# Transposes of the identity in TensorE's waits, in the ramp and in the router's end of an attention and mixture-of-experts kernel

## What was changed

A helper issues a number of transposes of the constant identity matrix, each 128x128 float32, into a PSUM bank that nothing else uses at that moment. It is called before most of the waits of the ramp (18, 24, 8, three times 4, 30, 8, 8, 6 and 8 transposes) and of the router's end (6, 16, 6, 14, 38, 22, 8 and 14). The results are never read, and no semaphore is changed.

```diff
+            def keep_busy(count, bank):
+                for _ in range(count):
+                    nc.tensor.transpose(bank[:, 0:P], ident[:], ident[:])
 ...
             def out_turn(h):
 ...
                 nc.tensor.matmul(ps_w[1][:, 1, 0:D], ones[:], vsum[h % 2][:], start=True, stop=True)
+                if h == NH - 1:
+                    keep_busy(6, ps_s[:, 1, :])
                 pe.wait_ge(o_saved, h + 1)
 ...
             def turn_x(gr):
                 b, c = gr // KC, gr % KC
+                if gr == NH // 2 - 1:
+                    keep_busy(16, ps_s[:, 1, :])
                 pe.wait_ge(x_ready, 2 * (gr + 1))
 ...
             def logits(gr):
+                if gr == NH // 2 - 1:
+                    keep_busy(6, ps_s[:, 1, :])
                 pe.wait_ge(xr_in, gr + 1)
 ...
             def first_maxima():
+                keep_busy(24, ps_o[:, 0, :])
                 mask_turn(0)
+                keep_busy(8, ps_o[:, 0, :])
                 pe.wait_ge(qmask_in, 1)
                 pe.wait_ge(kmask_in, 1)
                 for j in range(T):
                     if j == 3:
                         similarities(1)
                     if j >= 3:
+                        keep_busy(4, ps_w[1][:, 1, :])
                         pe.wait_ge(max_taken, j - 2)
                     maxima(0, j)
+                keep_busy(30, ps_w[1][:, 1, :])
 ...
                 if now:
                     cap_turn(i)
+                if i == 0:
+                    keep_busy(8, ps_w[1][:, 1, :])
 ...
                 if i == 0:
+                    keep_busy(8, ps_w[1][:, 1, :])
                     scores(i, 1)
                     products(i, 0)
                     mask_turn(n)
                     scores(i, 2)
+                    keep_busy(6, ps_w[0][:, 1, :])
 ...
                 if turn_n:
+                    if i == 0:
+                        keep_busy(8, ps_w[1][:, 1, :])
                     pe.wait_ge(max_taken, T * n + 1)
                     maxima(n, 1)
 ...
             pe.wait_ge(consts, 1)
+            keep_busy(18, ps_o[:, 0, :])
             for i in range(-2, NH + 1):
                 iteration(i)
 
+            keep_busy(14, ps_s[:, 1, :])
             pe.wait_ge(hot_done, 1)
             nc.tensor.matmul(ps_o[:, 0, 0:E], below[:], hot_sum[:], start=True, stop=True)
             nc.tensor.matmul(ps_o[:, 0, E:2 * E], ones[:], hot_sum[:], start=True, stop=True).then_inc(rank_done, 1)
+            keep_busy(38, ps_s[:, 1, :])
             for tt in range(NTT):
                 pe.wait_ge(lane_done, tt + 2)
 ...
             ins.then_inc(tok_full, 1)
+            keep_busy(22, ps_s[:, 1, :])
             pe.wait_ge(gate_ready, 1)
 ...
+            keep_busy(8, ps_s[:, 0, :])
             turn_block(1)
+            keep_busy(14, ps_s[:, 0, :])
             over_blocks(pe, block_pe)
```

## The computation

```python
q_assign = argmax(q_n . c_n); k_assign = argmax(k_n . c_n)      # q_n, k_n, c_n normalised
scores = where(q_assign == k_assign, scale * q @ k.T, -1e9)
attn_out = softmax(scores) @ v
x = attn_out as (1536, 512)
logits = x @ w_gate; e = argmax(logits); gate = softmax(logits)[e]
y = gate * (relu(x @ w1[e]) @ w2[e])
h = y @ w_in; out = (h * tanh(softplus(h))) @ w_out
```

## Baseline

| what | value |
|---|---|
| time, median of 3 runs | 886.05 us (883.79 to 886.52) |
| the profiled execution: its own time, and its span | 886.49 us, 884.4 us |
| busy share of TensorE, VectorE, ScalarE, GpSimd | 91%, 66%, 38%, 40% |
| TensorE busy in 11-22, 22-33, 33-44 us of the span | 5.38, 5.99, 8.67 us |
| the same, 80-265 us (attention) | 181.02 of 185.00 us |
| TensorE's waits in 0-120 us, longest first | 7.5 us for the centroids, 4.7 for a load, 3.9 for nat_v, 2.8 for natm |
| TensorE's waits in 290-380 us, longest first | 4.1 us for the lane tiles, 2.1 for the gates, 2.1 for the last x, 2.0 for hot_sum |
| wait for split weights at 396-401 us | 5.5 us |

### One profiled run, no edit

One profiled execution on the slowest core, in us unless ns is written; L12 is line 12 of the kernel. 1 busy time (PEld: TensorE's weight loads), 2 busy tenths in 40 slices (PEclk: granted clock), 3 DMA queues, 4 the chain that ended last, 5 costly groups with the idle time before them and its releaser, 6 DMA issues. The chain is left out here.

```text
span 884.4 us, 11801 instructions
## 1 busy us (share of the span) xinstructions
PE 801.5 (91%) x4001; PEld 648.2 (73%) x4002; DVE 581.5 (66%) x1076; ACT 334.8 (38%) x499; POOL 357.6 (40%) x281
## 2 busy tenths in 40 slices
PE   2699999999899995996999999958889999999994
PEld 2577777776677764774888888857778988988993
DVE  5566767777676626363555655548888778778774
ACT  1134343333243331223223333045545554554542
POOL 2332367546371001948556665134432322422323
PEclk9989999999899995896999999979999999999998
DMA  6222245333221004657567756461000000000000
GB/s 168 77 53 72 79 117 141 88 96 95 80 63 36 19 1 142 228 200 253 197 209 225 235 203 192 142 209 53 1 1 1 37 1 1 36 1 1 36 1 36
DMA packets 51421, 84.57 MB, mean 96 GB/s; under 512 B 17008, under 2 KB 23152, under 8 KB 51376
## 3 DMA queue, kind: packets, MB, share of 16 engines
q1 hardware_dynamic: 33200, 37.26, 14.5%
q10 hardware_dynamic: 15696, 38.61, 13.7%
q0 software_dynamic: 2480, 8.13, 2.5%
HBM read 59.59 MB, written 10.49 MB: 79 GB/s over the span
## 5 line engine op out<-in xcount | busy, mean ns | idle before, releaser
L584 POOL TENSOR_TENSOR w_lo<-stage,w_hi 128x1024 fp32r<-128x1024 f32 x56 | 132.8, 2396 | 96.3 <-ACT w_hi L722 91.1
L621 POOL TENSOR_TENSOR g_lo<-t_g,g_hi 128x384 fp32r<-128x384 f32 x64 | 65.3, 1020 | 196.7 <-ACT g_hi L765 196.7
L1183 PE MATMUL ps_o<-probs,v 128*65 128x384 f32 x384 | 143.7, 497 | 0.0
L722 ACT CAST w_hi<-stage 128x1024 fp32r<-128x1024 f32 x72 | 74.6, 1047 | 171.6 <-POOL w_lo L584 89.2
L673 ACT ACTIVATE probs<-ps_s 128x768 f32<-128x768 f32 x96 | 77.9, 811 | 138.4 <-PE ps_s L1172 138.4
L875 DVE TENSOR_REDUCE row_max<-ps_w 128x1 f32<-128x768 f32 x92 | 86.6, 955 | 51.6 <-PE ps_w L1228 51.5
L1446 PE MATMUL ps_in<-x_hi,w_hi 128*128 128x384 f32 x256 | 87.0, 340 | 1.5 <-DVE x_lo L1093 1.5
L1463 PE MATMUL ps_acc<-w_hi,g_hi 128*128 128x512 f32 x192 | 77.6, 404 | 11.2 <-ACT g_hi L765 8.5
L1446 PE MATMUL ps_in<-x_lo,w_hi 128*128 128x384 f32 x256 | 86.8, 339 | 0.0
L1446 PE MATMUL ps_in<-x_hi,w_lo 128*128 128x384 f32 x256 | 86.4, 338 | 0.0
L1183 PEld LDWEIGHTS ps_o<-probs,v 128*65 128x65 f32 x384 | 51.3, 139 | 40.1 <-issue 37.1
(11 more groups left out here) (206 smaller groups left out, 1722.0 us busy)
## 6 DMA issues: line engine op xcount, KB each, us to landing
stage<-in_moe_w_dram ACTq DMA_DIRECT2D x56, 512.0 KB, 3.9
zkq<-in_kq_dram SPq DMA_DIRECT2D x16, 384.0 KB, 3.4
q<-k SPq DMA_DIRECT2D x32, 192.0 KB, 3.3
x_in<-xb SPq DMA_DIRECT2D x17, 256.0 KB, 3.9
y_rows<-y_sb SPq DMA_DIRECT2D x16, 256.5 KB, 2.9
stage<-in_moe_w_dram SPq DMA_DIRECT2D x8, 512.0 KB, 4.5
stage<-in_moe_w_in_dram ACTq DMA_DIRECT2D x8, 512.0 KB, 4.9
stage<-in_moe_w_out_dram ACTq DMA_DIRECT2D x8, 512.0 KB, 4.1
```

The lines of the kernel that those rows point to most:

```text
L584: nc.gpsimd.tensor_tensor(w_lo[par][:, c, :], stage[:, c % STAGES, :], w_hi[par][:, c, :].bitcast(F32), ALU.subtract).then_inc(w_ready, 1)
L621: nc.gpsimd.tensor_tensor(g_lo[s % 2][:], t_g[:], g_hi[s % 2][:].bitcast(F32), ALU.subtract).then_inc(g_ready, 1)
L722: nc.scalar.copy(w_hi[par][:, c, :], stage[:, c % STAGES, :]).then_inc(w_hi_done, 1)
L1183: ins = nc.tensor.matmul(ps_o[0:D + 1, a, 0:HALF], v1[h % 3][:, j, 0:D + 1], probs[j % 2][:, a * HALF:(a + 1) * HALF], start=(j == 0), sto ...
```

## On the chip

The kernel now needs 1.4% less time.

The changed kernel takes 872.70 us (median of 4 runs, 870.95 to 875.87) against 886.21 us before: ratio 0.9857, interval 0.9824 to 0.9891. It is faster by 13.5 us, 1.4%. The profiled execution is the fastest of the four (870.95 us, span 868.9 us), and the one profiled before (886.49 us) lies near the top of its range, so the gain of 15.5 us between the two is some 2 us above the median's.

What follows compares the result with a forecast made beforehand. Where the change acts, the prediction took TensorE to wait for VectorE and ScalarE chains, then work at half speed; attention behind the ramp is bound by TensorE. Sum: 886 - 7 (ramp) - 6.5 (router's end), about 873 us; range 865 to 898 us.

Steps and rivals of the forecast that it cites:

- the router's term: Router's end: 16.6 us of TensorE work loses half, 8.3 us; after deductions for VectorE's pace and overrunning fillers, 6.5 us gained.
- the ramp's term: Ramp: about 20 us of work at half speed, halving saves 10 us, of which an estimated 7 us on the path.
- Do transposes hold the clock?: Waits of the ramp and router's end: transposes filling them hold the clock up, so half-speed work there takes half the time.
- The price of a transpose: Added transposes: 0.11 us each back to back at full clock, so 38, 4.1 us, fill the 4.10 us wait before lane matmuls.
- the rival: Ramp and router's end: transposes don't hold the clock, outlast waits by some 20 us; about 904 us, chance about 0.26.
- 1.3 us for the lane tiles: Router's end: about 1.3 us of the 8.3 us is paced by VectorE, which makes the lane tiles, so not gained.
- 0.5 us for transposes that overrun: Router's end: some 0.5 us of the 8.3 us goes to filler transposes that outlast their waits.
- the wait for split weights behind the first expert: Behind the first expert: gather and GpSimd's weight splits move along with the router's result, but this wait may keep one or two us.

## Review

### Why the prediction was right

The main cause of the 13.5 us (886.21 to 872.70 us, ratio 0.9857, 0.9824 to 0.9891): the transposes keep TensorE at the full clock through waits in which it fell to half before, so that the work behind each wait runs at up to twice the rate. In the ramp (the first iterations of attention) the same four products took 2.80 us before and 1.48 us after. The transposes shorten no wait of their own accord: with the 38 ahead of the lane matmuls left out, these came no later behind the matmuls before them (4.46 against 4.47 us). The prediction said this and gave 873 us. That its sum meets the median to within 0.3 us is in part luck: the router's term was 1 us too large, and the ramp's term, an estimate, stands against gains from 6.8 to 9.8 us. Point by point:

**Do transposes hold the clock?** The forecast hung on it, and they do. From the last head's matmul that sums v (vsum) to the first expert the granted clock was 0.57 on average before and 1.00 after, with TensorE busy 12.62 of 26.09 us before and 21.72 of 22.82 us after.

```profile
329.58:355.67 26.09, 12.62 (x60) 0.57 0.41 136
```

```profile
319.76:342.58 22.82, 21.72 (x183) 1.00 0.43 144
```

(Windows of TensorE, before and then after: length, busy time, clock, DMA share, GB/s.) Leaving out only the 38 transposes ahead of the lane matmuls brought a wait of 4.10 us back, the clock fell to 0.50 in it, and the 22 transposes behind went from 2.38 to 4.28 us. So the other outcome that the prediction named, 904 us with a clock that transposes don't hold, was ruled out. (Its own sum, 886 and some 20 us, makes 906, and the range, up to 898 us, left that outcome outside although it had a chance of 0.26.) The Trainium skill, TensorE: Matmul & The Clock Gate, Part 4, says that the full clock does not engage for transpose mode. For these float32 transposes the trace disagrees, and the measurement decides: with those 38 left out the clock stood at 0.50 behind the reopened wait, and by the end of the 22 transposes it was back at 1.00. At the start of the ramp, too, the similarities behind 18 transposes sped up from 1.03 to 0.82 us a group, where before, without transposes, both took 1.43 us and more.

**The price of a transpose** was estimated as 0.11 us at the full clock; 38 took 4.25 us, 0.112 us each. At the half clock the 0.25 us used for the rival was too high: 18 took 3.76 us, 0.21 us each.

**The ramp, forecast 7 us.** With the ramp's transposes alone the kernel gained 6.8 us (885.81 to 879.04). Between the two profiled executions it was 9.8 us, but in the one after the change the clock rose early, which made about 3 us (told in the last section). That the gain lasts, because attention is bound by TensorE, held: the lead was 9.4 us at the first head's vsum matmul (59.91 against 50.56 us) and 9.8 us at the last.

**The router's end, forecast 6.5 us,** was the term that was sized too high: 5.5 us by the traces, and 5.3 us with its transposes alone (885.81 to 880.48). The prediction halved all 16.6 us of TensorE's work there, and took off 1.3 us for the lane tiles and 0.5 us for transposes that overrun. The first came as foreseen: from the lane matmuls to the gate matmuls only 0.14 us was won, since VectorE paces the lane tiles (2.43 us for 12) and the 22 transposes end 0.2 us after the gates are ready (337.84 against 338.06 us). The second was too small. The gate matmuls, which were this line before the change,

```profile
350.31 2.75 PE L1360 MATMUL ps_s<-gate_in,at_lane 128*128 128x40 f32 x12 [2.08 <-DVE gate_in L1022]
```

became 1.25 us shorter (2.58 to 1.33 us to the next group), but the turn of the first rows behind them came only 0.32 us nearer to them: 8 transposes now stand between, for 0.93 us. The gather of those rows is issued at 336.33 us and lands 3.5 us later, at about 339.8 us, while the 8 run from 339.39 to 340.32 us: about half of the 0.93 us is the wait for the gather, the other half an overrun. That is read from the trace; no run was made without the 8. And the first small turns of that stretch ran at the full clock before already (0.59 us in both). The first expert gave the largest single piece: up to its first matmul with w2 it takes 6.52 us in place of 8.76 us.

**Nothing was given back.** The prediction let the wait for split weights behind the first expert keep one or two us; it grew from 5.5 to 5.8 us. GpSimd's first gather, which precedes its weight splits, moved from 348.74 to 336.33 us, 12.4 us sooner, with the router's result.

**A lift at the start is not enough.** With only the first 18 transposes the ratio to the kernel before was 0.9994 (0.9978 to 1.0009). The clock rose by 15 us and had fallen to 0.50 by 19 us, in the wait of 2.82 us for the first masks. What paid here was holding it through the waits that follow.

### What to carry to other kernels

Where dense matmul work lies behind a chain of short waits, look at what the same instruction takes before and after the chain; if it takes twice as long behind it, the wait costs more than its own length, and independent work sized to just end with the wait wins the rest back. Size it by the price at the full clock once the clock is full (at the half clock the first 18 took nearly twice as long and delayed the work behind them by 0.66 us), and fill the long waits of the chain: one of 4.1 us left open in the midst cost 2.45 us of this chain's 5.5. Count as gain only work that no other engine paces, and count what lies behind the chain too, here the first expert's matmuls.

### What the runs showed of the hardware that was not expected

The same instructions did not always meet the rise of the clock at the same place. By the durations it rose in the first similarities in the profiled execution of the full change, at 13 to 14 us, and at 14 to 15 us with only the first 18 transposes; in two others (with the router's transposes, or only the 38, taken out, which changes nothing before 320 us) it was still at half speed through both groups of similarities, up to 16 us, and rose in the 24 transposes behind. That made 2.0 us at the turn of the first masks (17.84 against 19.80 us in the run without the router's transposes) and about 3 us at the end of the ramp: the first head's vsum matmul started at 50.56 us in the full change, and at 53.67 and 54.12 us in the two others. Of the step from 2 to 3 us, 0.8 us arose in VectorE's steps behind the row maxima; why they took longer is open.

Nor did the clock always fall at the same place. Behind the same two waits of 0.4 and 1.05 us it fell at 43 us in the kernel before and stayed full with only the first 18 transposes, and the first head's vsum matmul started at 59.91 and at 56.04 us. So part of the differences between single executions of this kernel is the clock's and not the edit's.

The clock column can read 1.00 where TensorE runs at half speed: in all these traces it stands at 1.00 from the start until the clock first falls, while the durations show half speed in part of that time. In 22 to 33 us the kernel before shows the column at 1.00; with the first 18 transposes alone it shows 0.50. Both have TensorE busy 5.99 us with 27 instructions in that stretch, and the same maxima take 0.84 us in both, against 0.51 us at full speed. The durations decide.
